# Attention with its scores by rows, the probabilities turned by TensorE, and value products in two column groups

**Profile.** How to read it: one execution, slowest core, us unless ns; L and a number is a source line. 1 busy time by engine, 2 the same in 40 slices (tenths; PEclk the granted TensorE clock), 3 DMA queues, 4 the chain that set the end, 5 groups by cost and what they waited for, 6 DMA issues and landing times.

```text
span 798.0 us, 12805 instructions
## 1 busy us (share of the span) xinstructions
PE 776.1 (97%) x5029; PEld 707.4 (89%) x5029; DVE 406.6 (51%) x673; ACT 290.1 (36%) x421; POOL 163.5 (20%) x163
## 2 busy tenths in 40 slices
PE   7989999999999999999999999989999999999996
PEld 7879999999999999989999999978888888888885
DVE  5735545455454547867777777476250405232230
ACT  4344434444344612735454555345021201210011
POOL 2312313123120003470000000022141403232131
PEclk9999999999999999999999999999999999999999
DMA  7656646566476508657665555350001000000001
GB/s 161 139 126 138 154 101 156 129 143 154 102 222 138 179 1 285 216 151 235 221 207 207 202 210 207 107 212 1 1 3 51 1 0 1 27 26 1 1 13 40
DMA packets 76027, 93.11 MB, mean 117 GB/s; under 512 B 45968, under 2 KB 45968, under 8 KB 75984
## 3 DMA queue, kind: packets, MB, share of 16 engines
q1 hardware_dynamic: 73680, 86.20, 38.6%
q0 software_dynamic: 2304, 6.31, 2.1%
HBM read 59.31 MB, written 12.73 MB: 90 GB/s over the span
## 4 chain that ended last, share of the span: by engine, by line
PE 56%; DVE 2%; POOL 2%; issue 1%; ACT 1%; DMA 0%; POOLq 0%; ACTq 0%; DVEq 0%
PE psVD L1392 7%; PE psS L1459 6%; PE psS L1457 5%; PE psS L1458 5%; PE psS L1371 4%; PE psS L1372 4%; PE psS L1373 4%; PE psVD L1393 3%; PE psVD L1475 3%; PE psM L1475 3%; PE psM L1474 3%; PE psVD L1474 3%; PE psVD L1476 3%; PE psM L1476 3%; POOL xs_slots L1848 1%
## 5 line engine op out<-in xcount | busy, mean ns | idle before, releaser
L693 PE MATMUL psVD<-Vp,PT 128*128 128x128 f32 x1152 | 148.2, 275 | 0.0
L693 PEld LDWEIGHTS psVD<-Vp,PT 128*128 128x128 f32 x1152 | 143.9, 191 | 0.7
L1877 POOL TENSOR_TENSOR g_lo<-gf,g_hi 128x512 fp32r<-128x512 f32 x48 | 62.1, 1294 | 312.7 <-ACT g_hi L1604 312.5
L1067 DVE TENSOR_REDUCE neg_max<-psM 128x1 f32<-128x768 f32 x90 | 86.2, 958 | 60.7 <-PE psM L667 60.2
L504 DVE TENSOR_TENSOR w_lo<-w_raw,w_hi 128x1024 fp32r<-128x1024 f32 x88 | 105.4, 1223 | 17.7 <-ACT w_hi L500 17.7
L1833 DVE TENSOR_SCALAR tmin<-psS,alpha_c 128x512 f32<-128x512 f32 x48 | 36.0, 751 | 150.8 <-PE psS L1459 150.6
L893 ACT ACTIVATE PT<-psS 128x768 f32<-128x768 f32 x96 | 76.8, 811 | 71.6 <-PE psS L685 71.6
L1604 ACT ACTIVATE g_hi<-gf 128x512 fp32r<-128x512 f32 x48 | 30.4, 633 | 164.6 <-DVE gf L1836 164.6
L500 ACT ACTIVATE w_hi<-w_raw 128x1024 fp32r<-128x1024 f32 x88 | 88.8, 1055 | 0.0
L1392 PE MATMUL psVD<-ht,w_hi 128*128 128x448 f32 x256 | 81.7, 376 | 0.0
L1371 PE MATMUL psS<-xe_hi,w_hi 128*128 128x224 f32 x284 | 78.5, 276 | 1.9 <-DVE xe_lo L1728 1.9
(11 more groups left out here) (272 smaller groups left out, 1359.5 us busy)
## 6 DMA issues: line engine op xcount, KB each, us to landing
w_raw<-in_moe_w SPq DMA_DIRECT2D x18, 2048.0 KB, 9.1
xs_slots<-zero SPq DMA_DIRECT2D x8, 784.0 KB
K<-Kh SPq DMA_DIRECT2D x32, 192.0 KB, 3.0
w_raw<-in_moe_w_in SPq DMA_DIRECT2D x2, 2048.0 KB, 7.6
w_raw<-in_moe_w_out SPq DMA_DIRECT2D x2, 2048.0 KB, 10.4
xe_n<-xs_slots SPq DMA_DIRECT2D x16, 224.0 KB, 8.8
Qn<-in_q SPq DMA_DIRECT2D x16, 192.0 KB, 5.1
Kn<-in_k SPq DMA_DIRECT2D x16, 192.0 KB, 4.0
```

The source lines that it names most:

```text
L693: mm = pe.matmul(psV[:, PVS * t:PVS * t + P], PT[par][:, c, t * P:(t + 1) * P], Vp[par][:, c, :], start=(c == 0), stop=(c == T - 1))
L1067: nc.vector.tensor_reduce(neg_max[:, t:t + 1], ps[t % 2][:, 0:2, 0:HALF], AX.XY, ALU.max, negate=True).then_inc(s_nm, 1)
```

**Old kernel.**

| | us |
|---|---|
| median of 3 runs | 798.66 (797.52 to 801.93) |
| profiled execution, time | 800.27 |
| profiled execution, span of its trace | 798.0 |
| TensorE busy | 776.1 |
| VectorE busy | 406.6 |
| ScalarE busy | 290.1 |
| POOL busy | 163.5 |

**Reference program.**

```
# q, k, v: (2, 8, 768, 64); centroids: (8, 16, 64); 16 heads in all
q_assign = argmax(q_n @ c_n.T); k_assign = argmax(k_n @ c_n.T)
mask = q_assign[:, None] == k_assign[None, :]
scores = where(mask, q @ k.T / 8, -1e9)
scores -= scores.max(-1);  attn = exp(scores)
attn /= attn.sum(-1) + 1e-9
x = attn @ v                      # -> (1536, 512), heads side by side
x = moe(x)                        # 8 experts, each token goes to one
return (leaky(x @ w_in)) @ w_out  # 512 -> 2048 -> 512
```

**Change tried.** Scores are made once, with Q as stationary operand: 128 queries by 768 keys. From one tile in PSUM, VectorE takes the maximum, and ScalarE the exponential with the negative maximum as its bias and the row's sum as second output. The exponentials go to Pq (two tiles). TensorE turns each tile with six transposes into psM, and ScalarE copies psM into PT. The value product has V as weights (64 columns) and PT as moving operand (384 columns): one half of the queries goes to the PSUM partitions 0 to 63, the other to 64 to 127. The result has features on its partitions; VectorE copies it, TensorE turns it with three transposes, VectorE scales it with the reciprocals of the sums. The 1/8 of the scores now goes into the copy of Q. The row of maxima, the diagonal, the ones in K2 and V, and POOL's part in them are gone. Raw inputs and one-hots are turned in halves in psD, and the copies of K's halves go to VectorE. The stacks have a new order.

```diff
-            def max_tile(par, t, ps=psM):
-                for h in range(2):
-                    mm = pe.matmul(ps[:, h, 0:HALF], Q1[par][0:QK1, t * P:(t + 1) * P],
-                                   K1[par][0:QK1, h * HALF:(h + 1) * HALF], start=True, stop=True)
-                mm.then_inc(s_mx, 1)
...
-                    pe.matmul(psS[:, b + h, 0:HALF], K1[par][0:QK1, t * P:(t + 1) * P],
-                              Q1[par][0:QK1, h * HALF:(h + 1) * HALF], start=True, stop=False)
+                    pe.matmul(psS[:, b + h, 0:HALF], Q1[par][0:QK1, t * P:(t + 1) * P],
+                              K1[par][0:QK1, h * HALF:(h + 1) * HALF], start=True, stop=False)
...
-                for c in range(i % 2 * (T // 2), (i % 2 + 1) * (T // 2)):
-                    mm = pe.matmul(psV[:, PVS * t:PVS * t + P], PT[par][:, c, t * P:(t + 1) * P],
-                                   Vp[par][:, c, :], start=(c == 0), stop=(c == T - 1))
+            def turn_probs(g, t):
+                pe.wait_ge(s_exp, T * g + t + 1)
+                if not (isinstance(g, int) and g == 0 and t == 0):
+                    pe.wait_ge(s_pt, T * g + t)
+                for c in range(T):
+                    mm = pe.transpose(psM[:, c // 3, (c % 3) * P:(c % 3 + 1) * P],
+                                      Pq[t % 2][:, c * P:(c + 1) * P], ident[:, :])
+                mm.then_inc(s_ptt, 1)
+            def out_tiles(par, i):
+                for c in (2 * i, 2 * i + 1):
+                    for h in range(2):
+                        mm = pe.matmul(psV[h * D:(h + 1) * D, 0:HALF], Vp[par][:, c, :],
+                                       PT[par][:, c, h * HALF:(h + 1) * HALF], start=(c == 0), stop=(c == T - 1))
+                return mm
+            def turn_out(g):
+                pe.wait_ge(s_ot, g + 1)
+                for i in range(T // 2):
+                    mm = pe.transpose(psV[:, i * P:(i + 1) * P], ot[:, i * P:(i + 1) * P], ident[:, :])
+                mm.then_inc(s_pv, 1)
...
+            def keep_probs(g, par, t):
+                act.wait_ge(s_ptt, T * g + t + 1)
...
+                nc.scalar.activation(
+                    PT[par][:, :, t * P:(t + 1) * P].rearrange("p (h c) n -> p h c n", h=2),
+                    psM[:, :, 0:HALF].rearrange("p h (c n) -> p h c n", n=P), ACT.Copy).then_inc(s_pt, 1)
+            def exp_tile(g, par, t):
+                act.wait_ge(s_nm, T * g + t + 1)
...
+                nc.scalar.activation(split3(Pq[t % 2][:, :]), psS[:, b:b + 2, 0:HALF], ACT.Exp,
+                                     bias=neg_max[:, t:t + 1],
+                                     accum_out=row_sum[:, par, t:t + 1]).then_inc(s_exp, 1)
...
+            def row_maximum(g, t):
+                dve.wait_ge(s_s, T * g + t + 1)
...
+                nc.vector.tensor_reduce(neg_max[:, t:t + 1], psS[:, b:b + 2, 0:HALF], AX.XY, ALU.max,
+                                        negate=True).then_inc(s_nm, 1)
```

More of the change, by code:

```diff
@@ L701, in keep_warm @@
+            def keep_warm(n, ps=psV):
                 for _ in range(n):
[L702 removed]
+                    pe.matmul(ps[:, 0:P], ident[:, :], ident[:, :], start=True, stop=True)
             pe.wait_ge(s_const, 1)
@@ L735, in _, with slot, score @@
-            keep_warm(WARM3)
-            pe.wait_ge(s_nm, T)
-            max_row(0)
-            keep_warm(WARM3)
-            def slot(j, odd, prev, nxt, nxt2):
+            pe.wait_ge(s_raw, 4)
+            def slot(j, odd, p2, nxt, nxt2):
                 g = 2 * j + odd
-                second = isinstance(g, int) and g == 1
-                after = nxt or not odd
-                def maximum(t):
+                p1 = p2 or odd
+                onehots, raws = odd and nxt, odd and nxt2
+                after_first = not (isinstance(g, int) and g == 1)
+                def score(t):
@@ L773, in slot @@
+                        pe.wait_ge(s_asm2[odd], 64 * (j + 1))
+                    if p1 or t >= 2:
                         pe.wait_ge(s_exp, T * g + t - 1)
                     score_tile(odd, t)
-                    if t == 0 and prev and nxt and not odd:
-                        dots_across(j + 1)
-                    if t > 0 and after:
-                        maximum(t - 1)
-                    if t > 0 and prev and not second:
-                        output(t - 1)
-                    if second and 2 <= t < 5:
-                        out_half(0, t + 4)
@@ L783, in slot @@
-                    if t == 1 and prev and nxt and not odd:
-                        transpose_dots(j + 1)
-                if prev and not second:
-                    output(T - 1)
-                if after:
-                    maximum(T - 1)
-                if not prev:
-                    pe.wait_ge(s_v[0], 16)
-                    pe.wait_ge(s_exp, T)
-                    keep_warm(WARM5, 0)
-                    pe.wait_ge(s_nm, 2 * T)
-                    out_half(0, 0)
-                    out_half(0, 1)
@@ new lines, in slot @@
+                if not odd and nxt:
+                    dots_across(j + 1)
+                if onehots:
+                    pe.wait_ge(s_oneh, j + 2)
+                    transpose_half(oh_n, 0, s_oht)
+                if p1:
+                    turn_probs(g - 1, T - 2)
+                if p2:
+                    out_tiles(odd, 2).then_inc(s_pvo, 1)
+                score(1)
+                if not odd and nxt:
+                    transpose_dots(j + 1)
+                if onehots:
+                    pe.wait_ge(s_oh, 2 * j + 2)
+                    transpose_half(oh_n, 1, s_oht)
@@ L848, in _ @@
             transpose_tile(pe, 1)
-            for u in range(T):
+            turn_probs(NH - 1, T - 2)
+            logits(pe, 0)
+            pe.wait_ge(s_exp, T * NH)
+            transpose_tile(pe, 2)
+            turn_out(NH - 2)
+            logits(pe, 1)
+            transpose_tile(pe, 3)
+            turn_probs(NH - 1, T - 1)
+            for u in range(2, T):
                 logits(pe, u)
```

601 lines of the change are left out of this document (290 added, 311 removed).

**Effect.** The kernel now needs 2.5% less time.

The changed kernel takes 778.95 us in the median of 4 runs (777.89 to 780.99), the kernel before 798.52 beside it (797.52 to 801.93). The ratio is 0.9752, 95% interval 0.9731 to 0.9773: 19.6 us less. The profiled execution took 780.99 us, with a span of 779.3; the mean granted clock is 0.993, as before.

A forecast was written before the change was run, and what follows sets the result against it. TensorE, busy 776.1 of 798.0 us, was taken as the bound; start -7.4, pairs -3.1, -11.7, -1.4, +2.9, logits +3.6, last products -3.2 sum to -20.3, so 798.66 becomes 778.4 us. Its own range is 770 to 787, chance 0.52.

The forecast's parts named there:

- the chain of exponentials: Score tile, maximum, exponential, then the score tile two places on; its 2.5 us of waits take half a pair's saving.
- the same two places that lose: Last pair of heads, 2.9 us more, and the tile transposes and logits behind it, 3.6 us more with waits.
- S: Score tile of four matmuls on TensorE, taken as 0.68 us, a little over the 0.65 read.
- T: Six TensorE transposes of one tile of probabilities, 0.66 us.
- O: Block of value products, two chunks by two halves, taken as 1.42 us with both column groups running at once.
- K: ScalarE's 768-column copy of a turned tile, queued in front of the exponential, 0.81 us.
- E: ScalarE's exponential with bias column and sum output, taken as 0.95 us, bounds 0.90 and 1.10.
- Rival 2: ScalarE's exponential and copy are dearer, adding 0.25 us at four places of a pair: 787 us; chance 0.08.
- rival 4: Column groups of value blocks do not overlap, 2.64 us a block instead of 1.42: 840 us; chance 0.12.
- Rival 3: Each change of column grouping around value blocks costs 0.15 us, 96 changes, 14 us: 793 us; chance 0.12.
- Pair: Two heads of attention, an even and an odd slot: 30.9 us against 33.24, TensorE's work alone 28.4.
- Rival 1: The attention's waits are hidden and a pair is TensorE's 28.4 us: 19 us less, 760; chance 0.13.

The follow-up runs named there:

- the full-width kernel: Changed kernel without column groups: two 128-column matmuls per value block instead of four of 64, second half of the rows left out; 766.06 us.
- two blocks: Changed kernel with each head's value products in two blocks of three chunks instead of three blocks of two; 786.0 us, ratio to before 0.9821.

**Why the prediction was right, and where it was off.**

The mechanism was the predicted one: less TensorE work for a head, about half of the saving taken by the chain of exponentials (by the estimate in the point on the pair), a start nearly 7 us sooner, and the same two places that lose. The time of 778.95 lies 0.6 us from the 778.4, but part of that is luck: in the profiled runs the sum at the next stage was 3.4 us too large, and 2.4 us came where I had none.

- **Start.** 20.89 against 20.3: the wait is for the last one-hot stack, as said. Half of the miss is my own sum: 19.43 and two issues of 0.6 are 20.6. What I had not seen is that the idle 2.3 us before it is followed by 1.2 GHz, which costs 1.5 us by the run with warm-up products. Pair 0 took 26.7 against my 26.0, so at the full clock it would have been 25.2: here two errors nearly cancelled. The mean clock of the whole is as before, since the kernel before has a stretch at 1.2 GHz at 347 us and the changed one has none there; that is the 1.8 us of the later stages. Both have one more, at 521 and at 502.5.
- **S, T, O, K, E.** S about 0.65, T 0.61 to 0.66, O 1.44 to 1.45 against 1.42, K 0.81, E 0.90 against 0.95 (its lower bound), with a read of 0.20 of which 0.09 is on the path. Rival 2 is out; so is rival 4, by the blocks' 1.45 and the reordered halves.
- **Rival 3 was true as a mechanism.** In and out cost 0.30 to 0.35, so a change costs about 0.15, the very price that I had put on it, and 96 changes 14.4 us. It did not bring 793, since I had put some of it into the sum without knowing: S + O + T was 2.76 where the bare passes take 2.65, and is 2.95. The missing 0.2 us shows in the two segments that TensorE bounds (3.91 for 3.55, with two such changes and the cluster products, and 2.97 for 2.76). In the segments bound by the chain the reader was quicker than my sums of ends: K 0.91 after the transposes' start, not 1.04, and E 0.71 after K, not 0.76; so 5.00 stands for 4.99, of other parts. The Trainium skill, TensorEngine Tiling (Array Packing), section Tiling Modes, says that changing the mode drains TensorE. The trace agrees: a block's first weight load waits 0.25 us, and in the full-width kernel that wait is gone. The price comes from these runs alone.
- **Step that failed:** "the exit costs 0.13 at most. The entry, too, lay behind a wait." I took the entry as free and left 0.10 for both (O = 1.42 over 1.32). By the weight loads the entry is 0.25 behind a score tile and 0.15 behind transposes, and entry and exit together are 0.30 to 0.35. By the matmuls' starts the 0.30 is spread otherwise (0.08 before the block, 0.16 in it, 0.06 behind it), so only the sum of entry and exit is sure.
- **Pair.** 31.45 against 30.9. TensorE's own work is 28.4 + 6 x 0.2 = 29.6 by my estimate. The rest, 1.85 us, is put down to the chain: the half transposes gave back 59% of their work, the third buffer 0.79 of these 1.85 us. That all of the remainder is chain is not shown.
- **Rival 1** (all waits hidden, 760) fell with the waits before tiles 3 and 5. **Rival 4** was 3 us too dear (48 x 1.22 makes 837, not 840), which changes nothing.
- **End.** Pair 7 within 0.1 us, last products within 0.1. The logits phase lost 2.7, not 3.6: none of the 0.5 us of waits that I had added came, and the 0.25 that TensorE waited there before is gone, too.

**What to carry to other kernels.**

Price a change of array shape from both sides, entry and exit, and count the changes; one wide block pays only when the chain of the other engines does not go through it. A full-width product with zeros beside the operand, in a rounded format, can beat column groups in full float32: here a block takes 0.71 us against 1.45, with no switch, at the price of digits. To learn what an engine is worth when a chain runs through it, take a known piece of its work away and look at the period, not at busy shares or waits. And before a difference far from the edit is explained, the granted clock and the counts of the instructions there should be compared: the 1.7 us behind the gathers without the sums look like an effect of the edit, and were one stretch at 1.2 GHz.

**What the runs showed of the hardware that was not expected.**

- Two column groups work beside each other whatever the order of a block's four matmuls in the queue: halves alternating 1.44 us, one after the other 1.45.
- The exponential with a sum output is followed by a separate read of 0.20 us on ScalarE. It starts 0.79 after the exponential does, and score tile 5 started 0.05 after its end.
- Runs of one kernel fall into steps by their mean granted clock: with two blocks, 782.0 and 782.3 at 0.998, 785.9 and 786.1 at 0.994, 786.7 and 787.6 at 0.991; the changed kernel 777.9 at 0.998 and 781.0 at 0.993. A stretch at 1.2 GHz of 3.4 us (327.4 to 330.8 in the kernel with warm-up products) costs about half of that. Removing the idle time at one place took the stretch away there; the profiled run had one at another place, and the median was no lower.
